# The running state of a chunked linear attention, kept head by head on two row halves, with its products in 64x64 quarters

**Profiler page.** One profiled execution on the slowest core, in us unless ns is written; L12 is line 12 of the kernel. 1 busy time (PEld: TensorE's weight loads), 2 busy tenths in 40 slices (PEclk: granted clock), 3 DMA queues, 4 the chain that ended last, 5 costly groups with the idle time before them and its releaser, 6 DMA issues.

```text
span 816.8 us, 18114 instructions
## 1 busy us (share of the span) xinstructions
PE 805.9 (99%) x6953; PEld 782.8 (96%) x6953; DVE 631.1 (77%) x1371; ACT 466.6 (57%) x1037; POOL 347.2 (43%) x350
## 2 busy tenths in 40 slices
PE   8999999999999999999999999999999999999998
PEld 6888999999999999999999999999999999999998
DVE  8889777776777777777644688888888888888896
ACT  5554433443434334434356777777777777777776
POOL 5877553333343534433126543343434343433332
PEclk9999999999999999999999999999999999999999
DMA  9776243323223333240034401210010202020000
GB/s 288 220 201 195 91 123 105 129 80 129 81 93 131 122 104 128 81 144 31 2 116 127 164 2 49 73 50 25 9 65 1 74 1 73 1 73 1 2 24 25
DMA packets 36952, 70.10 MB, mean 86 GB/s; under 512 B 3524, under 2 KB 24068, under 8 KB 36868
## 3 DMA queue, kind: packets, MB, share of 16 engines
q1 hardware_dynamic: 36820, 68.91, 25.9%
q10 hardware_dynamic: 48, 0.05, 0.0%
HBM read 56.95 MB, written 11.99 MB: 84 GB/s over the span
## 4 chain that ended last, share of the span: by engine, by line
PE 88%; DVE 5%; POOL 2%; ACT 1%; issue 1%; DMA 1%; SPq 0%; DVEq 0%; POOLq 0%; ACTq 0%
PE h L698 32%; PE acc L711 13%; PE acc L713 13%; PE acc L712 12%; PE s L698 10%; PE x L674 2%; PE s L637 2%; PE s L652 2%; DVE r_f L1300 2%; PE s L617 2%; PE s L667 1%; DVE r_f L1298 1%; DMA raw_in<-w1i 1%; DVE g_f L1308 0%; POOL w_in L1526 0%
## 5 line engine op out<-in xcount | busy, mean ns | idle before, releaser
L698 PE MATMUL h<-xT,w_in 128*128 128x384 f32 x1536 | 305.9, 341 | 1.4 <-DVE w_in L1364 0.9
L698 PEld LDWEIGHTS h<-xT,w_in 128*128 128x128 f32 x1536 | 266.3, 188 | 5.5 <-DVE w_in L1364 1.1
L871 ACT ACTIVATE t_f<-h 128x384 f32<-128x384 f32 x192 | 94.1, 490 | 280.7 <-PE h L698 280.6
L711 PE MATMUL acc<-w_out,g_hi 128*128 128x320 f32 x756 | 237.1, 314 | 0.7 <-POOL g_lo L1600 0.3
L713 PE MATMUL acc<-w_out,g_lo 128*128 128x320 f32 x756 | 233.6, 309 | 0.0
L712 PE MATMUL acc<-w_out,g_hi 128*128 128x320 f32 x756 | 232.3, 307 | 0.0
L1600 POOL TENSOR_TENSOR g_lo<-g_f,g_hi 128x384 fp32r<-128x384 f32 x123 | 125.9, 1024 | 204.0 <-ACT g_hi L871 204.0
L1288 DVE TENSOR_TENSOR g_f<-h,t_f 128x384 f32<-128x384 f32 x128 | 71.2, 556 | 107.9 <-ACT t_f L871 107.4
L711 PEld LDWEIGHTS acc<-w_out,g_hi 128*128 128x128 f32 x756 | 142.0, 188 | 2.0 <-issue 1.1
L712 PEld LDWEIGHTS acc<-w_out,g_hi 128*128 128x128 f32 x756 | 142.1, 188 | 0.0
L713 PEld LDWEIGHTS acc<-w_out,g_lo 128*128 128x128 f32 x756 | 141.8, 188 | 0.0
(11 more groups left out here) (160 smaller groups left out, 834.3 us busy)
## 6 DMA issues: line engine op xcount, KB each, us to landing
qk_s<-qk SPq DMA_DIRECT2D x24, 512.0 KB, 4.7
kvo_s<-kvo SPq DMA_DIRECT2D x24, 484.0 KB, 4.9
x_dram<-stage SPq DMA_DIRECT2D x8, 960.0 KB, 4.2
xT<-x_dram SPq DMA_DIRECT2D x8, 960.0 KB, 4.8
D<-g_dram SPq DMA_DIRECT2D x42, 128.0 KB
qe<-q SPq DMA_DIRECT2D x24, 160.0 KB, 3.2
out<-x SPq DMA_DIRECT2D x24, 160.0 KB, 1.8
eG_b<-e_dram SPq DMA_DIRECT2D x42, 80.0 KB
```

The lines of the kernel that those rows point to most:

```text
L698: last = nc.tensor.matmul(bank[:, 0:BLOCK], w(a), x[:, k, :], start=(n == 0), stop=(n == 7))
L711: nc.tensor.matmul(acc[t][:, 0:DM], hi[:, r], w_out[:, 0, j, :], start=(j == 0), stop=False)
L871: copy = lambda o, i, **k: nc.scalar.activation(o, i, ACT.Copy, **k)
```

**Starting point.**

| what | value |
|---|---|
| median of 3 runs | 818.16 us (818.14 to 820.23) |
| the profiled execution | 818.53 us, its span 816.8 us |
| TensorE busy | 805.9 us (99%) |
| VectorE, ScalarE, GpSimd busy | 631.1, 466.6, 347.2 us |
| granted TensorE clock | full in all slices |
| DMA in the first 20.4 us | 288 GB/s |
| one load of `kvo_s`, of `qe` | 484 KB, 160 KB |
| GpSimd mask `Cm<-C,own` | 44 of them, 42.9 us busy |

**Task.**

```python
for t in range(S):
    m_new = np.maximum(f_gate[:, :, t] + m, i_gate[:, :, t])
    f_stab = np.exp(f_gate[:, :, t] + m - m_new)
    i_stab = np.exp(i_gate[:, :, t] - m_new)
    C = f_stab[:, :, None, None] * C + i_stab[:, :, None, None] * np.einsum('bhd,bhe->bhde', vt, kt)
    n = f_stab[:, :, None] * n + i_stab[:, :, None] * kt
    h_tilde = np.einsum('bhde,bhe->bhd', C, qt)
    nq = np.einsum('bhd,bhd->bh', n, qt)[:, :, None]
    y[:, :, t] = o * h_tilde / np.maximum(np.abs(nq), 1.0)
...
h = x @ w_in;  x1 = np.maximum(0.01 * h, h) @ w_out       # first MLP
h = x1 @ w_in2; out = (h * np.cos(h)) @ w_out2            # second MLP
```

**Patch.** The state is kept head by head: head `h` of the first four on partitions 0 to 39, of the last four on 64 to 103, four heads side by side. A state product is now one head's keys (64 columns, of which 40 are the head's) times that head's 41 value columns, and the carried product is one head's queries times one head's state. Both go round the four 64x64 quarters of TensorE; there are twice as many matmuls, each with half as many columns. To have each head's values on both row halves of positions, keys are sorted anew and half of the values are loaded a second time; `q3` and `eG_b` are spread over 128 partitions instead of 80. `C` has six slots in place of two, and the mask, `Cm` and their waits are gone.

```diff
-PACK, GROUPS = 2, 4
+STATES = 6
 VD = HD + 1
-KVO = DM + HEADS * VD + DM
+KV = DM + HEADS * VD + SIDE * VD
+KVO = KV + DM
...
-        qe = sb("qe", [P, BUFS, GROUPS, CHUNK])
-        kw = sb("kw", [P, 2, DM])
-        C = sb("C", [P, SUBS, GROUPS * PACK * VD])
-        Cm = sb("Cm", [P, 2, SUBS, GROUPS * PACK * VD])
-        own = sb("own", [P, PACK, VD])
+        qe = sb("qe", [P, BUFS, SIDE, CHUNK])
+        kw = sb("kw", [P, 2, DM + SUB - HD])
+        C = sb("C", [P, STATES, SIDE * VD])
...
-                sp.dma_start(qe[0:ROWS, p, :, :].rearrange("p g t -> p (g t)"),
+                sp.dma_start(qe[:, p, :, :].rearrange("p g t -> p (g t)"),
...
-                for i in range(PACK):
-                    x = e_dram[c, bass.ds(b, 1), i::PACK]
-                    n = len(range(i, HEADS, PACK))
-                    sp.dma_start(eG_b[HD * i:HD * (i + 1), p, 0:n, :], x.to_broadcast([HD, n, CHUNK])).then_inc(done, 16)
+                for e in range(2):
+                    x = e_dram[c, bass.ds(b, 1), SIDE * e:SIDE * (e + 1)].rearrange("a h t -> a (h t)")
+                    sp.dma_start(eG_b[side(e), p, :, :].rearrange("p h t -> p (h t)"),
+                                 x.to_broadcast([SUB, SIDE * CHUNK])).then_inc(done, 16)
...
                 for u in range(SUBS if c < CHUNKS - 1 else 1):
-                    for g in range(2):
+                    for j in range(2):
                         for e in range(2):
-                            k = (SIDE * u + PACK * g) * HD
-                            last = nc.tensor.matmul(unit_banks(b, c)[e][0:ROWS, group_cols(2 * u + g)],
-                                                    kw[side(e), c % 2, k:k + ROWS],
-                                                    v_s[side(e), c % BUFS, u, PACK * g:PACK * (g + 1), :].rearrange("p h d -> p (h d)"),
-                                                    start=True, stop=True)
+                            k = (SIDE * u + 2 * e + j) * HD
+                            for r in range(2):
+                                v = v_s[side(r), c % BUFS, u, 2 * r + j, :] if e == r else vx_s[side(r), c % BUFS, u, j, :]
+                                last = nc.tensor.matmul(unit_banks(b, c)[r][side(e), head_cols(2 * u + j)],
+                                                        kw[side(r), c % 2, k:k + SUB], v, start=True, stop=True)
...
-                pe.wait_ge(C_done, middle(b, c))
-                for g in range(GROUPS):
+                pe.wait_ge(F_done, middle(b, c))
+                for h in range(SIDE):
                     for u in range(SUBS):
                         if c == 0 and u == 0:
                             continue
-                        state = Cm[0:ROWS, (c - 1) % 2, 1, :] if u == 0 else Cm[0:ROWS, c % 2, 0, :]
-                        last = nc.tensor.matmul(unit_banks(b, c)[g // 2][side(u), OUT:OUT + 2 * PACK * VD][:, group_cols(g % 2)],
-                                                qe[0:ROWS, c % BUFS, g, side(u)], state[:, group_cols(g)], start=False, stop=True,
-                                                skip_group_check=True)
+                        state = C[:, state_slot(c, u - 1), head_cols(h)]
+                        for e in range(2):
+                            last = nc.tensor.matmul(unit_banks(b, c)[e][side(u), OUT:OUT + SIDE * VD][:, head_cols(h)],
+                                                    qe[rows_of(e), c % BUFS, h, side(u)], state[rows_of(e), :], start=False, stop=True,
+                                                    skip_group_check=True)
...
-                        for g in range(GROUPS):
-                            r = group_cols(g)
-                            last = nc.vector.scalar_tensor_tensor(C[0:ROWS, u, r], C[0:ROWS, 1 - u, r],
-                                                                  eG_b[0:ROWS, c % BUFS, g, SUB * (u + 1) - 1:SUB * (u + 1)],
-                                                                  unit_banks(b, c)[g // 2][0:ROWS, group_cols(SUBS * u + g % 2)],
+                        for h in range(SIDE):
+                            last = nc.vector.scalar_tensor_tensor(now[:, head_cols(h)], C[:, state_slot(c, u - 1), head_cols(h)],
+                                                                  eG_b[:, c % BUFS, h, SUB * (u + 1) - 1:SUB * (u + 1)],
+                                                                  unit_banks(b, c)[h // 2][:, head_cols(2 * u + h % 2)],
...
-            def own_state(b, c):
-
-                pool.wait_ge(own_step, 3)
-                for u in range(SUBS if c < CHUNKS - 1 else 1):
-                    ...
-                    nc.gpsimd.tensor_tensor(heads(Cm[0:ROWS, c % 2, u, :]), heads(C[0:ROWS, u, :]),
-                                            mine.to_broadcast([ROWS, GROUPS, PACK * VD]), ALU.mult).then_inc(C_done, 1)
...
-        "kvo": np.concatenate([in_sides(k), in_sides(v1), flat(chunked(o_gate))], axis=-1),
+        "kvo": np.concatenate([in_pairs(k).reshape(BATCH, CHUNKS, P, -1), in_sides(v1), crossed(v1), flat(chunked(o_gate))], axis=-1),
```

More of the change, by code:

```diff
@@ L113, in build @@
         D = sb("D", [P, BUFS, SIDE, CHUNK])
-        eG_b = sb("eG_b", [P, BUFS, GROUPS, CHUNK])
+        eG_b = sb("eG_b", [P, BUFS, SIDE, CHUNK])
         kvo_s = sb("kvo_s", [P, BUFS, KVO])
-        qe = sb("qe", [P, BUFS, GROUPS, CHUNK])
-        kw = sb("kw", [P, 2, DM])
-        C = sb("C", [P, SUBS, GROUPS * PACK * VD])
-        Cm = sb("Cm", [P, 2, SUBS, GROUPS * PACK * VD])
-        own = sb("own", [P, PACK, VD])
+        qe = sb("qe", [P, BUFS, SIDE, CHUNK])
+        kw = sb("kw", [P, 2, DM + SUB - HD])
+        C = sb("C", [P, STATES, SIDE * VD])
         nrm = sb("nrm", [P, 2, HEADS])
@@ L130, in build @@
         v_s = kvo_s[:, :, DM:DM + HEADS * VD].rearrange("p n (u h d) -> p n u h d", u=SUBS, h=SIDE)
-        o_s = kvo_s[:, :, DM + HEADS * VD:KVO]
+        vx_s = kvo_s[:, :, DM + HEADS * VD:KV].rearrange("p n (u j d) -> p n u j d", u=SUBS, j=2)
+        o_s = kvo_s[:, :, KV:KVO]
         GH = BATCH * HEADS
@@ L143, in build @@
         sel = x2[:, :, :].rearrange("p t d -> p (t d)")[:, 0:SIDE * CHUNK].rearrange("p (h t) -> p h t", h=SIDE)
-        pairs = x1[:, 1, 0:GROUPS * PACK * HD].rearrange("p (g n) -> p g n", g=GROUPS)
         ident_r = g_hi[:, 0, 0:P]
@@ L191, in build @@
         F_done = sem("F_done")
-        own_step = sem("own_step")
-        C_done = sem("C_done")
+        pad_done = sem("pad_done")
         nrm_step = sem("nrm_step")
@@ L208, in build @@
         sel_done = sem("sel_done")
-        pairs_done = sem("pairs_done")
         blank_done = sem("blank_done")
@@ L254, in late, with head_cols, rows_of, state_slot @@
             return unit(b, c) - TILES + 1
[L256 to L260, removed]
+        OUT = SUBS * SIDE * VD
+        def head_cols(h):
+            return slice(VD * h, VD * (h + 1))
+        def rows_of(e):
+            return slice(SUB * e, SUB * e + HD)
+        def state_slot(c, u):
+            return (SUBS * c + u) % STATES
         def side(g):
@@ L629, in unit_state @@
                 if isinstance(b, int) and unit(b, c) == 0:
+                    pe.wait_ge(pad_done, 1)
                     pe.wait_ge(kw0_done, 1)
@@ L721, in turn_columns @@
                     for e in range(2):
-                        mine = ident[0:GH, 0:GH].rearrange("p (b e h) -> p e b h", b=BATCH, e=2)[:, e]
+                        eye = ident[0:GH, 0:GH]
+                        if k == 0:
+                            mine = eye.rearrange("p (b e h) -> p e b h", b=BATCH, e=2)[:, e]
+                        else:
+                            mine = eye.rearrange("p (b i r j) -> p r b i j", b=BATCH, i=2, r=2)[:, e]
                         last = nc.tensor.matmul(x_bank[side(e), at:at + n], x[:, t:t + SUB], mine, start=True, stop=True)
@@ L816, in spread_scales @@
             def spread_scales(c):
-                for g in range(GROUPS):
-                    last = nc.tensor.matmul(scale_bank(c)[0:ROWS, g * CHUNK:(g + 1) * CHUNK], pairs[:, g, :],
+                for h in range(SIDE):
+                    last = nc.tensor.matmul(scale_bank(c)[:, h * CHUNK:(h + 1) * CHUNK], sel[:, h, :],
                                             keep_all[:, c * CHUNK:(c + 1) * CHUNK], start=True, stop=True)
@@ L836, in _ @@
             turn_columns(f_s, 1, 0)
-            pe.wait_ge(pairs_done, 1)
             spread_scales(0)
@@ L889, in first_scales @@
                 act.wait_ge(eG_spread, c + 1)
-                copy(eG_b[0:ROWS, c, :, :].rearrange("p g t -> p (g t)"), scale_bank(c)[0:ROWS, :]).then_inc(eG_done, 1)
+                copy(eG_b[:, c, :, :].rearrange("p g t -> p (g t)"), scale_bank(c)[:, :]).then_inc(eG_done, 1)
             def first_state():
                 act.wait_ge(U_done, 1)
-                for e in range(2):
-                    last = copy(C[0:ROWS, 0, 2 * PACK * VD * e:2 * PACK * VD * (e + 1)], unit_banks(0, 0)[e][0:ROWS, 0:2 * PACK * VD])
```

(51 more changed lines are left out.)

**Outcome.** Run time went down by 0.64%.

The changed kernel takes 814.52 us (median of 5, 812.17 to 816.60) against 818.16 us (5 runs, 818.08 to 820.23): ratio 0.9936, 95% interval 0.9914 to 0.9958. A second set of runs gave 812.05 us (4 runs, 811.56 to 813.71) against 818.50 us (14 runs, 818.08 to 824.07): 0.9918 (0.9889 to 0.9947). So it is faster, by 0.6 to 0.8%.

A forecast was written before the change was run, and what follows sets the result against it. TensorE was taken to bound the kernel where the change acts: 818.2 - 6.6 (saturated units) + 0.9 (start) = 812.5 us, range 809.8 to 815.8 us, with chances of faster 0.88, the same 0.06, slower 0.06.

The forecast's parts named there:

- The saving a unit: In saturated units 3 to 23: carried and state groups fall to 0.56 us each, saving 0.15 + 0.18 = 0.33 us.
- the step on the loads: At the start: 0.53 MB more loads for three units go ahead of the first weight piece, 1.9 us lost.
- The gain in the start: At the start: VectorE and GpSimd lose work, perhaps 1 us gained.
- The mask on GpSimd: At the start: two of GpSimd's 0.8 us masks, right ahead of the gating, go; part of the 1 us gain.
- net term of 0.9 us: At the start: 1.9 us lost to larger loads against 1 us gained from less work, 0.9 us added.

**Why the prediction was right, and where its steps were wrong.**

The forecast was 812.5 us (809.8 to 815.8), faster; measured were 814.52 and, in a second set of runs, 812.05 us.

**The main cause.** The state products (keys times values) and the carried products (queries times state) now run in four 64x64 quarters of TensorE, and the units of the attention that sit in the saturated first MLP became shorter. In blocks 1 to 6 of that MLP, which hold 18 units, the kernel before needs 324.83 us; the changed kernel needed 318.04 and 318.05 us in two profiles. That is 6.8 us, 0.38 us a unit, and it is there in every profile of every variant of the changed kernel (within 0.15 us). In block 7 and the second MLP nothing differs (397.6 us in all). A profile at full clock adds up to the 6.9 us by which its span is shorter: blocks 1 to 6 gave 6.8 us, block 0 gave 0.9 us, and the start took 0.8 us back.

**The saving a unit: right mechanism, terms off both ways.** It was put at 0.33 us, by giving the two changed groups the cost of the within products (scores times values, already in quarters), 0.56 us. They cost 0.59 and 0.60 us, so they save 0.26 us. What was left out is that the within group itself shortened, from 0.56 to 0.44 us, without any edit: it used to be followed by a group in another shape of the array (80 rows by 64 columns) and is now followed by one in the same quarters. It is the shape and not the width of what follows: with the kernel before's carried group split into products of 41 columns on 80 rows the within group took 0.60 us, with an 82-column carried group in quarters behind it 0.46 us (both in the start). The 0.56 us thus held some 0.12 us for the change of shape. The Trainium skill, in "TensorEngine Tiling (Array Packing)", Key Properties, says that changing the tiling mode drains the engine; the trace agrees, with these 0.12 us. That the sum a unit came out near the forecast is in part luck, as the two errors partly cancel.

**That quarters and not narrower matmuls gave this** shows from both sides. In the kernel before, with its 82-column products of the first three units split into pairs of 41 columns, the state group grew from 0.74 to 1.30 us, 41 ns an entry, and the kernel took 822.32 us instead of 818.50. In quarters the same number of entries of the same width takes 0.60 us, 19 ns an entry. And with 82 columns kept but in quarters (the same variant, whose second head of each pair gets the wrong keys) the state group of 16 entries took 0.45 us instead of 0.74.

**The start: the step on the loads failed.** The prediction had the larger loads delay the first weight piece by 1.9 us. The traces show ScalarE's first split of the weights at 17.34 us without a wait and, in the second profile, at 17.80 us after a wait of 0.36 us, where in the kernel before it had waited until 18.42 us. In the first 18 us the queues moved 5.67 MB at a mean of 315 GB/s, against 4.92 MB at 273 GB/s before: the added bytes went through at a higher rate. Nor did they matter elsewhere: with 192 KB a unit taken off the loads the kernel took 814.36 us and TensorE stopped at the same places as without.

**What the start paid instead was the supply of TensorE's own instructions.** TensorE stopped in the middle of groups, with no wait in the program, after 220, 346 and 472 matmul entries, 0.41 to 1.78 us at a time and 2.3 us together. With four matmuls put ahead at the very start, the later two stops moved by their 8 entries. With the matmuls of the first three units back to the earlier number (which gives half of the heads the wrong keys and queries), the stops shrank from 2.28 to 0.50 us and block 0 began at 30.51 us instead of 32.67. The profile's instruction queue moves one block of 16 KB for every 251 to 253 matmuls and weight loads of TensorE, and in each of the profiles with stops TensorE went on 2.2 to 3.1 us after such a transfer is listed. In the kernel before a transfer is listed at 21.8 to 22.0 us; TensorE is slower to use its block up there, reaches entry 346 only at 24.7 us, 2.7 to 2.9 us later, and does not stop. Between the last two stops the changed kernel ran its 126 entries in 2.9 us; the kernel before needs 5.4 us from entry 220 to entry 346. The Trainium skill, in "Runtime: NRT & Kernel Launch", Instruction fetch mechanics, says that instructions are refilled in 16 KiB blocks of 256 and that crossing a block is mostly hidden. The distance of 252 matmuls and weight loads agrees with the first; for the second, the stops of up to 1.78 us decide against it in such a stretch. That the refill is the reason rests on the place of the stops, their distance from the transfers and the density of the matmuls; no run changes the refill itself, and why a stop at one place is 0.41 us in one profile and 1.78 us in another stays open.

**The gain in the start: put at 1 us, for work that VectorE and GpSimd lose.** In the first profile, where no stop fell ahead of it, TensorE came to its first carried group 0.61 us sooner than in the kernel before (21.39 against 22.00 us), mostly by its own shorter groups. VectorE's state update ahead of the gating took 1.51 instead of 1.82 us. The mask on GpSimd, which the prediction counted, was all but hidden: it and the first product behind it ended at 25.7 us, while VectorE had its own reciprocal to do until 25.9 us, and TensorE waited for no mask. So a gain was there, but not from where it was expected. With the matmuls of units 0 to 2 as few as before, block 0 began 1.4 us sooner than in the kernel before (30.51 against 31.88 us), but that kernel's groups are also shorter than the changed kernel's, so the change's own gain without stops is not measured by it. In the unaltered kernel at full clock the start was a loss of 0.8 us (32.67 us). The prediction's net term of 0.9 us was near that by luck: a delay that did not occur stood in for one that it had not seen.

**The spread between executions is in part the clock.** The profile of 814.6 us and that of 809.9 us are the same kernel with equal stops (2.36 and 2.28 us). In the first the granted clock was at its lower level of 1.2 GHz in 28 to 32 us, after a stretch of 4 us in which TensorE was busy for 2.22 us, and it fell a second time in block 0 (0.58 in 52 to 56 us): its start is 2.8 us and its block 0 is 1.9 us longer. That makes up the 4.7 us between them, and part of the 2.5 us between the two medians may be of this kind. It is not all: one execution of the first set took 814.54 us at a mean clock of 1.0. Whether the stops make the fall likelier stays open: in the faster profile TensorE was busy for only 2.65 us of 24 to 28 us, and the clock stayed at 2.4 GHz. The kernel before also loses clock in some executions (818.08 to 824.07 us).

**What to carry to other kernels.**

Price a group of small matmuls by the distance between the starts of groups, by how many of them fall on one tile of the array, and with its neighbours: the shape of the group that follows is in that distance. Here 8 entries on one tile cost 0.71 us and 8 on each of two tiles 0.72 us. Halving the columns saved little on a matmul (46 to 41 ns, 45 to 34 ns); filling all four quarters is what cut it to 19 ns. Where such groups stand close together, count instructions as well as columns: keep the number of small matmuls down there, or put long ones between them, as the first MLP does here.

**What the runs showed of the hardware that was not expected.**

- TensorE can stop where the program has no wait: up to 1.78 us, at intervals of 126 matmul entries, moved by 8 entries by 8 entries of filler, and ending 2.2 to 3.1 us after a 16 KB transfer is listed on the instruction queue.
- Halving the columns of a matmul from 82 to 41 in the two-tile shapes changed its cost from 46 to 41 ns (state products) and from 45 to 34 ns (carried products) only.
- A group on half of its tiles costs as much as the whole group: 8 entries 0.71 and 16 entries 0.72 us on 80 rows, 16 entries 0.57 and 32 entries 0.58 us in quarters.
- A group next to one of the same tile shape was 0.12 us shorter (0.44 against 0.56 us).
- More bytes went through in the same time: in the first 18 us 5.67 MB in 2795 packets at 315 GB/s, against 4.92 MB in 2496 packets at 273 GB/s. Over the whole kernel it is 76.63 MB in 34,329 packets against 70.10 MB in 36,952. Why is not shown.
